# Dense products in Strassen's seven-product form for 2048 of 2304 tokens, all attention ahead of them, low weight halves on GpSimd and VectorE in turn

## The edit

The 160 attention steps that score and one more run first, in the way of the first 49 before: transposes on TensorE for all 32 heads, no float16 planes. The last six steps, which score nothing, stand among the first blocks of the dense part. During them GpSimd computes four sums of quadrants of each of layer 1's weights (one 128x512 sum per head; layer 2's follow during the dense part of layer 1) and stores them in HBM. 256 tokens go the plain way, in 64 blocks of 12 matmuls over 256 tokens. The other 2048 tokens go in 2 groups ("units") of 1024 per layer, each product of a 2x2 block matrix in seven products instead of eight, with the operand sums and the result sums of the Winograd form: per half of the hidden dimension 14 slots of the first product (G) and 14 of the second (Q), each of 12 matmuls over 512 columns. Sums of x and of g are made in place on VectorE, every operand is split on ScalarE (high) and VectorE (low), and results are added from PSUM into SBUF by ScalarE and VectorE. The low part of weight pieces with an even number stays on GpSimd, the odd ones go to VectorE. The factor s and the constant b of layer 1 move behind w_out. The diff, cut to its core:

```diff
+GROUP_ORDER = [1, 2, 3, 6, 7, 5, 4]
+INNER_ORDER = [1, 3, 2, 6, 7, 5, 4]
...
+HALF_ORDER = [("G", 0, 2), ("G", 0, 6), ("G", 0, 7), ("G", 0, 5), ("G", 1, 1), ("G", 0, 3), ("G", 0, 4),
+              ("G", 1, 2), ("G", 1, 6), ("G", 1, 7), ("G", 1, 5), ("Q", 0, 1), ("G", 1, 3), ("G", 1, 4),
+              ("Q", 1, 1), ("Q", 0, 3), ("Q", 1, 3), ("Q", 0, 2), ("Q", 1, 2), ("Q", 0, 6), ("Q", 1, 6),
+              ("Q", 0, 7), ("Q", 1, 7), ("Q", 0, 5), ("Q", 1, 5), ("NEXT", 0, 0), ("Q", 0, 4), ("Q", 1, 4)]
...
+def dense_slots():
+    slots = [("N", 0, k, 0) for k in range(32)]
+    for half in range(8):
+        if half % 4 == 0:
+            slots.append(("G", half, 0, 1))
+        for kind, of, p in HALF_ORDER:
+            if kind != "NEXT":
+                slots.append((kind, half, of, p))
+            elif half == 3:
+                slots.append(("N", 1, 0, 0))
+            elif half < 7:
+                slots.append(("G", half + 1, 0, 1))
+        if half == 3:
+            slots += [("N", 1, k, 0) for k in range(1, 32)]
+    return slots
...
+    TURNED = BH
...
+    FIRST = TILES + 1
+    LAST = TILES + NT + 2
+    TAIL_SLOTS = {2 * i + 1: FIRST + i for i in range(LAST - FIRST)}
...
+        def low_weights(eng, w):
+            eng.wait_ge(w_hi_done, w + 1)
+            hi = wh[:, w % RING, :, :].rearrange("p k n -> p (k n)").bitcast(F32)
+            return eng.tensor_tensor(wl[:, w % RING, :, :].rearrange("p k n -> p (k n)"), w_raw[:, w % RAW, :], hi,
+                                     ALU.subtract)
+        def pool_weights(pool, w):
+            if w < len(SLOTS) and w % 2 == 0:
+                low_weights(pool, w).then_inc(w_lo_pool, 1)
+        def dve_weights(dve, w):
+            if w < len(SLOTS) and w % 2 == 1:
+                low_weights(dve, w).then_inc(w_lo_dve, 1)
...
+        def pe_group(pe, half, of, p):
+            w = AT[("G", half, of, p)]
+            unit = half // 2
+            if half == 0 and of == 0 and p == 1:
+                pe.wait_ge(pt_lo_done, TILES)
+                pe.wait_ge(o_done, BH)
+            pe.wait_ge(xop_lo_done, xop_count(unit, p))
+            lo_ready(pe, w)
+            fresh = p in (1, 2, 7)
...
+                elif p == 2 and half and of == 0:
+                    pe.wait_ge(c21_done, pair(half - 1, 1, j))
+                elif p == 2 and half:
+                    pe.wait_ge(y_full[21], (half - 1) * 2 + j + 1)
+                elif p == 6:
+                    pe.wait_ge(snap_done[1], pair(half, of, j))
+                elif p == 7:
+                    pe.wait_ge(c11_done, pair(half, of, j))
+                elif p == 5:
+                    pe.wait_ge(snap_done[6], pair(half, of, j))
+                elif p == 3:
+                    pe.wait_ge(snap_done[5], pair(half, of, j))
+                elif p == 4:
+                    pe.wait_ge(c22_done, pair(half, of, j))
+                for k in range(2):
+                    hi, lo = wh[:, w % RING, 2 * j + k, :], wl[:, w % RING, 2 * j + k, :]
+                    pe.matmul(acc, hi, xop_h[:, p - 1, k, :], start=(k == 0 and fresh), stop=False,
+                              skip_group_check=not fresh)
+                    pe.matmul(acc, hi, xop_l[:, p - 1, k, :], start=False, stop=False, skip_group_check=not fresh)
+                    mm = pe.matmul(acc, lo, xop_h[:, p - 1, k, :], start=False, stop=(k == 1),
+                                   skip_group_check=not fresh)
+                mm.then_inc(visit_done, 1)
...
+            buf = gop_at(half, p) % 2
+            fresh = p in (1, 2, 3, 7)
+            for k in range(4):
+                if k % 2 == 0:
+                    pe.wait_ge(gop_lo_done, gop_count(half, p, k // 2))
+                hi, lo = wh[:, w % RING, k, :], wl[:, w % RING, k, :]
+                pe.matmul(acc, hi, gop_h[:, buf, k, :], start=(k == 0 and fresh), stop=False,
+                          skip_group_check=not fresh)
+                pe.matmul(acc, hi, gop_l[:, buf, k, :], start=False, stop=False, skip_group_check=not fresh)
+                mm = pe.matmul(acc, lo, gop_h[:, buf, k, :], start=False, stop=(k == 3), skip_group_check=not fresh)
+            mm.then_inc(visit_done, 1)
...
+        def act_snap(act, half, of, p):
+            quad = {1: 11, 6: 21, 5: 22}[p]
+            if half:
+                act.wait_ge(gop_lo_done, gop_count(half - 1, {1: 5, 6: 4, 5: 4}[p], of))
+            for j in range(2):
+                act.wait_ge(visit_done, visit(("G", half, of, p), j))
+                act.activation(g_raw[:, quads(quad), 2 * of + j, :], x_bank(half, of, j), ACT.Copy)\
+                    .then_inc(snap_done[p], 1)
...
+        def dve_hidden(dve, half, of, quad):
+            if half < 4:
+                return
+            for j in range(2):
+                home = g_raw[:, quads(quad), 2 * of + j, :]
+                dve.wait_ge(f_done, hid_count(half, of, quad, j))
+                source = x_bank(half, of, j) if quad == 12 else home
+                dve.tensor_tensor(home, source, t_buf[:, j, :], ALU.subtract).then_inc(g_done, 1)
+        def dve_c11(dve, half, of):
+            for j in range(2):
+                home = g_raw[:, quads(11), 2 * of + j, :]
+                dve.wait_ge(visit_done, visit(("G", half, of, 2), j))
+                dve.wait_ge(snap_done[1], pair(half, of, j))
+                dve.tensor_tensor(home, z_bank(half, of, j), home, ALU.add).then_inc(c11_done, 1)
...
+        def act_gop(act, half, p, c):
+            at = gop_at(half, p)
+            if at >= 2:
+                h, i = divmod(at - 2, 7)
+                act.wait_ge(visit_done, visit(("Q", h, 1, INNER_ORDER[i])))
+            if p in (1, 2, 3):
+                act.wait_ge(g_done, hid_count(half, c, GOP_QUAD[p], 1))
+            else:
+                act.wait_ge(gt_done, gt_count(half, p, c))
+            act.activation(gop_h[:, at % 2, 2 * c:2 * c + 2, :], g_tiles(GOP_QUAD[p], c), ACT.Copy)\
+                .then_inc(gop_hi_done, 1)
+        def dve_gop(dve, half, p, c):
+            buf = gop_at(half, p) % 2
+            part = slice(2 * c, 2 * c + 2)
+            dve.wait_ge(gop_hi_done, gop_count(half, p, c))
+            dve.tensor_tensor(gop_l[:, buf, part, :], g_tiles(GOP_QUAD[p], c), gop_h[:, buf, part, :].bitcast(F32),
+                              ALU.subtract).then_inc(gop_lo_done, 1)
+        def dve_gt(dve, half, p, c):
+            g11, g12, g21, g22 = (g_tiles(quad, c) for quad in (11, 12, 21, 22))
+            if p == 5:
+                dve.wait_ge(g_done, hid_count(half, c, 12, 1))
+                dve.wait_ge(gop_lo_done, gop_count(half, 1, c))
+                dve.tensor_tensor(g11, g12, g11, ALU.subtract).then_inc(gt_done, 1)
+            elif p == 7:
+                dve.wait_ge(g_done, hid_count(half, c, 22, 1))
+                dve.wait_ge(gt_done, gt_count(half, 5, c))
+                dve.tensor_tensor(g12, g22, g12, ALU.subtract).then_inc(gt_done, 1)
+            elif p == 6:
+                dve.wait_ge(gop_lo_done, gop_count(half, 3, c))
+                dve.wait_ge(gt_done, gt_count(half, 7, c))
+                dve.tensor_tensor(g22, g22, g11, ALU.subtract).then_inc(gt_done, 1)
+            else:
+                dve.wait_ge(gop_lo_done, gop_count(half, 2, c))
+                dve.wait_ge(gt_done, gt_count(half, 6, c))
+                dve.tensor_tensor(g21, g21, g22, ALU.subtract).then_inc(gt_done, 1)
...
+        def dve_add_y(dve, half, quad, m, source):
+            y = y_home(half, quad, m)
+            if half < 4:
+                return dve.scalar_tensor_tensor(out=y, in0=source, scalar=sb_c[:, 0:1], in1=y, op0=ALU.mult,
+                                                op1=ALU.add)
+            return dve.tensor_tensor(y, source, y, ALU.add)
...
+        def dve_xt(dve, unit, p):
+            if unit > 3:
+                return
+            x11, x12, x21, x22 = (x_tiles(unit, quad) for quad in (11, 12, 21, 22))
+            if p == 5:
+                dve.wait_ge(xop_lo_done, xop_count(unit, 1))
+                if unit < 2:
+                    dve.wait_ge(x_done, (3 + unit) * KD)
+                else:
...
+        def dve_inner(dve, half, m, p):
+            nxt = half // 2 + 1
+            if p == 1:
+                if m == 0:
+                    dve_hidden(dve, half, 1, 22)
+                else:
+                    dve_hidden(dve, half, 1, 21)
+                    dve_gt(dve, half, 5, 1)
+                    dve_gt(dve, half, 7, 0)
+                dve_y(dve, half, 11, m)
+            elif p == 3:
+                if m == 0:
+                    dve_gop(dve, half, 2, 0)
+                    dve_gop(dve, half, 2, 1)
+                    dve_gt(dve, half, 7, 1)
+                    dve_gt(dve, half, 6, 0)
+                else:
+                    dve_gt(dve, half, 6, 1)
+                dve_y(dve, half, 12, m)
+            elif p == 2:
+                if m == 0:
+                    dve_gop(dve, half, 6, 0)
```

(86 more changed lines are left out.)

1119 lines of the change are left out of this document (625 added, 494 removed).

## The program it belongs to

```python
# attention: q, k, v (4, 8, 576, 64)
scores = q @ k.T / sqrt(64) + bias        # bias (8, 576, 576) from a 32-wide relu net of log distances
attn = exp(scores - max); attn /= sum(attn) + 1e-9
x = (attn @ v) as (2304, 512)
# layer 1: w_in (512, 2048), w_out (2048, 512)
g = s * relu(x @ w_in) ** 2 + b
x = g @ w_out
# layer 2
h = x @ w2_in;  g = h - tanh(h)
out = g @ w2_out
```

## The kernel as it stood

| what | before |
|---|---|
| time, median of 3 runs | 1087.61 us (1086.62 to 1088.65) |
| the profiled execution: span | 1083.7 us |
| TensorE matmul busy | 1049.4 us (97%) |
| TensorE weight load busy | 910.9 us (84%) |
| VectorE busy | 625.6 us (58%) |
| ScalarE busy | 728.5 us (67%) |
| GpSimd busy | 705.3 us (65%) |
| granted TensorE clock | 1.000 |
| HBM read / written | 155.22 / 15.71 MB |
| chain of waits that ended last | PE 69%, ACT 14%, issue 7%, DVE 6%, POOL 2% |

### One profiled run, no edit

The page is one execution under the profiler, slowest core; times in us unless marked ns, Lnnn a source line. Parts: engine busy times, 40 slices in busy tenths (PEclk is TensorE's granted clock), DMA queues, the critical chain, the costliest instruction groups (busy, mean ns, idle before and its releaser), DMA issues.

```text
span 1083.7 us, 16943 instructions
## 1 busy us (share of the span) xinstructions
PE 1049.4 (97%) x5682; PEld 910.9 (84%) x5682; DVE 625.6 (58%) x1131; ACT 728.5 (67%) x1473; POOL 705.3 (65%) x670
## 2 busy tenths in 40 slices
PE   6689999999999999999999999999999999999998
PEld 2178888888888888888888888888888888999998
DVE  7978878656875575577747755761450451440640
ACT  8979888767777687677758766873553553552652
POOL 1057877777878688868777887766455455455553
PEclk9999999999999999999999999999999999999999
DMA  5788879898889788987997799754333333333331
GB/s 190 255 277 262 276 199 211 215 261 221 199 218 268 200 203 242 231 224 192 257 251 178 191 269 247 183 152 120 112 114 97 102 116 123 120 117 104 99 119 63
DMA packets 190673, 202.59 MB, mean 187 GB/s; under 512 B 131181, under 2 KB 135066, under 8 KB 190586
## 3 DMA queue, kind: packets, MB, share of 16 engines
q1 hardware_dynamic: 190442, 201.42, 68.3%
q10 hardware_dynamic: 144, 0.07, 0.0%
HBM read 155.22 MB, written 15.71 MB: 158 GB/s over the span
## 4 chain that ended last, share of the span: by engine, by line
PE 69%; ACT 14%; issue 7%; DVE 6%; POOL 2%; DMA 1%; DVEq 0%; SPq 0%; POOLq 0%; ACTq 0%
PE ps_f L991 19%; PE ps_f L993 19%; PE ps_f L992 19%; ACT x_raw L377 2%; DVE g_buf L1051 2%; PE ps_o L592 2%; ACT planes L688 2%; PE ps_s L636 2%; ACT gh L1004 2%; PE ps_o L595 2%; DVE g_buf L1054 2%; PE ps_s L637 1%; ACT ps_t L700 1%; ACT ps_s L700 1%; ACT stage L394 1%
## 5 line engine op out<-in xcount | busy, mean ns | idle before, releaser
L948 POOL TENSOR_TENSOR wl<-w_raw,wh 128x512 fp32r<-128x512 f32 x318 | 417.4, 1317 | 249.7 <-ACT wh L941 248.4
L991 PE MATMUL ps_f<-gh,wh 128*128 128x464 f32 (+1 forms) x640 | 242.8, 379 | 2.9 <-DVE g_buf L1051 2.3
L991 PE MATMUL ps_f<-xh,wh 128*128 128x464 f32 (+1 forms) x640 | 240.8, 376 | 2.1 <-DVE g_buf L1051 1.5
L993 PE MATMUL ps_f<-xh,wl 128*128 128x464 f32 (+1 forms) x640 | 237.4, 371 | 0.0
L992 PE MATMUL ps_f<-gl,wh 128*128 128x464 f32 (+1 forms) x640 | 237.3, 371 | 0.0
L992 PE MATMUL ps_f<-xl,wh 128*128 128x464 f32 (+1 forms) x640 | 237.1, 371 | 0.0
L993 PE MATMUL ps_f<-gh,wl 128*128 128x464 f32 (+1 forms) x640 | 237.1, 371 | 0.0
L941 ACT ACTIVATE wh<-w_raw 128x512 fp32r<-128x512 f32 x318 | 196.5, 623 | 48.9 <-PE ps_f L993 48.4
L991 PEld LDWEIGHTS ps_f<-gh,wh 128*128 128x128 f32 x640 | 120.8, 189 | 16.6 <-DVE g_buf L1051 3.4
L991 PEld LDWEIGHTS ps_f<-xh,wh 128*128 128x128 f32 x640 | 120.5, 188 | 15.7 <-DVE g_buf L1051 2.3
L993 PEld LDWEIGHTS ps_f<-xh,wl 128*128 128x128 f32 x640 | 120.1, 188 | 13.5
(11 more groups left out here) (129 smaller groups left out, 1703.9 us busy)
## 6 DMA issues: line engine op xcount, KB each, us to landing
w_raw<-in_w_out SPq DMA_DIRECT2D x80, 512.0 KB, 3.6
w_raw<-in_w_in SPq DMA_DIRECT2D x79, 512.0 KB, 3.6
bias_t<-bias_flat SPq DMA_DIRECT2D x128, 288.0 KB, 4.0
bias_flat<-stage SPq DMA_DIRECT2D x36, 295.5 KB, 2.3
k_raw<-in_kt SPq DMA_DIRECT2D x32, 288.0 KB, 4.0
q_raw<-in_qt SPq DMA_DIRECT2D x32, 288.0 KB, 3.6
v_raw<-in_vt SPq DMA_DIRECT2D x23, 288.0 KB, 3.3
bias_t<-bias_flat SPq DMA_DIRECT2D x31, 144.0 KB, 4.0
```

The costliest lines, as they stand in the source:

```text
L948: pool.tensor_tensor(wl[:, b % RING, :, :], raw_block(b), wh[:, b % RING, :, :].bitcast(F32), ALU.subtract).then_inc(w_lo_done, 1)
L991: pe.matmul(acc, hi, rhs_h[:, k0 + kk, 0:T], start=(first and kk == 0), stop=False)
L993: mm = pe.matmul(acc, lo, rhs_h[:, k0 + kk, 0:T], start=False, stop=(last and kk == 3))
```

## Measured

New time over old: 1.137, so slower.

| | before | after |
|---|---|---|
| time, median of 4 runs | 1087.11 us | 1235.78 us |
| ratio after / before | | 1.137 (95%: 1.134 to 1.140) |
| profiled execution, span | 1083.7 us | 1236.2 us |
| granted TensorE clock, mean | 1.000 | 0.956 |
| HBM read / written | 155.22 / 15.71 MB | 163.98 / 32.55 MB |

The change makes the kernel 148.7 us slower. The first parts of the page of the kernel after: busy time, then the span in 40 slices.

What follows compares the result with a forecast made beforehand. TensorE was taken to set the end: dense start 356 + dense matmuls 713 + 5 for six late steps = 1074 us; stalls of 30, 15 and 6 us brought it to 1125 us, range 1080 to 1165.

Steps and rivals of the forecast that it cites:

- three terms of the sum: Whole kernel: dense start at 356 us and stalls of 30, 15 and 6 us; clock and small gaps had no term.
- the dense start: Attention run alone first: 112 more steps of 1.86 us after the first 49 put the dense part's start at 356 us.
- the stalls: Dense part: 30 us at three odd halves, 15 us on 256-token blocks, 6 us on other waits and last stores.
- one was 12 us too large: Dense matmuls after the change: 624 + 89 = 713 us of TensorE time.
- The dense matmuls: Dense part: 2,688 matmuls of 512 columns and 768 of 256 take 713 us, against about 804 us before.
- Attention's cost beside dense work: Kernel before: the 23 heads beside dense work cost only 131 us of the old 935 us.
- the row from which the prediction took the engines' pace: Attention alone, before: TensorE shows 39.1 of 40 us, ScalarE 36.0, VectorE 35.3, so no faster pace was expected.
- the next half catches up on part: After an odd half's second products, with VectorE's 56 us beside TensorE's 39, the next half recovers part of the delay.
- even halves, with 37 us of VectorE's work in TensorE's 39: Second-product slots of even halves: VectorE's 37 us fit in TensorE's 39 us; no stall was put there.
- scaled the short one: VectorE's subtraction from two SBUF tiles: at least 0.62 us for 464 columns, 1.05 us median beside GpSimd, scaled to new sizes.

## Looking back

### Why the prediction was wrong

It forecast 1125 us (1080 to 1165) and the kernel took 1235.8. The direction was right; three terms of the sum were too small, by 119 us together (55 for the dense start, 38 for the stalls, 26 for the clock and small gaps, which had no term), and one was 12 us too large.

**The main cause of the outcome.** Attention was cheap where it stood. With the attention steps beside the dense work taken out of the kernel before, it took 955.7 instead of 1086.5 us: 131 us for 23 heads. Run first and alone, all 32 heads take 352 us of TensorE's time and 6 us of late steps, against 90 + 131 us before: 138 us more, of which 47 us go away with the new transfers of weight sums. Strassen's form cuts the dense matmuls from 802 to 701 us, but TensorE waits for 89 us in them, most of it for VectorE, which makes the operand sums and low parts (without the sums 31 us are left), and another 26 us go at half clock and in small gaps. 138 - 101 + 115 = 152 us, against a difference of 152.5 us between the two profiled spans.

**The dense matmuls: right.** The 713 us for 2,688 matmuls of 512 columns and 768 of 256 measured 701 us, since 512 columns came 0.227 us apart and not 0.232. The kernel before was put at 804 us and has 802.

**Attention's cost beside dense work: right.** It was read off as 131 us, and the kernel before without those steps gave 130.8.

**The dense start, 112 more steps of 1.86 us to 356 us: 55 us too early.** This is the first step that failed. It carried on the pace of the steps that ran alone before (9.3 us a head), which held without the new transfers. The change adds 1 MB of loads and 1 MB of stores of weight sums every four heads, and I left them out of the sum. Without these transfers (and the sums) attention took 305 us instead of 352 and the kernel 1191.8; cut into pieces of 256 KB, 327 and 1213.7; issued from a second queue, 349 and 1237.4. So the DMA engines had too little time to spare for them: between 90 and 130 us of the kernel before, the row from which the prediction took the engines' pace, their busy share was already 0.88 at 270 GB/s, and these two numbers were not read. The other 8 us remain without the transfers too (dense start at 363.8 us); there the last three heads come 12 to 18 us apart.

**The stalls in the dense part, 30 us at three odd halves, 15 us at the 256-token blocks and 6 us elsewhere: 89 us.** The second step that failed. VectorE's load was sized well: 56 us in the second products of an odd half was forecast, and 58 to 61 us were busy in halves 1 and 3. The wrong steps were that "the next half catches up on part" and that even halves, with 37 us of VectorE's work in TensorE's 39, would not stall. The even halves waited 6 and 7.5 us in layer 1 and 3 each in layer 2, the odd ones 15, 14, 10 and 5. The 256-token parts waited 8 and 12 us (15 forecast). An even half had 39 to 40 us of VectorE's work in layer 1, as much as TensorE's own matmuls there take (38 us). That it stalls for want of slack, an operand having two buffers and its chain of split, sum and split going through two engines, is my reading; no run tests it apart from the amount of work. With the sums of g and x left out on VectorE, the waits fell to 31 us and the kernel to 1158.4 us.

**GpSimd beside VectorE.** The prediction quoted both the stretched subtraction of 464 columns (1.05 us) and the shortest (0.62 us), and scaled the short one, which gives 1.37 us for 1024 columns. In the change it took 1.43 us, and 1.23 us with nothing of the weights on GpSimd, so little was lost by that. Putting all low weight parts on VectorE made the kernel 21 us faster, all on GpSimd 21 us slower.

**The clock: in no term.** TensorE spent 109 us at the lower level (1.2 GHz) while it had been at the upper one (2.4 GHz) all through before. Matmuls of 512 columns came 0.427 us apart there, and the dense ones at half clock cost about 19 us more than at full clock; the other 7 of the 26 us are small gaps. That is an upper bound of what the clock cost in the dense part: keeping TensorE busy with extra transposes in four of the long waits raised the clock from 0.96 to 0.99 around the first of them and left the dense part's length as it was (823 against 822 us), because TensorE then waited for VectorE. The Trainium skill, page "TensorE: Matmul & The Clock Gate", section "HAM oscillation — how this bites in real kernels", describes waits for data that make the clock fall and the work after them start slow; the trace shows this after a wait of 6.5 us, with the distances 0.43 and then 0.23 us. In attention the half clock fell away together with the transfers (48 to 3 us), and I can't say which share of the 47 us it was.

**What stays open.** Whether loads or stores of the sums weigh more was not tried, nor Strassen's form with attention left beside it. How much of the stalls comes from the amount of VectorE's work and how much from the chain of each operand is open too: moving two x sums and two splits to other slots left the time as it was (1232.0 us), and 97 us more of low weight parts on VectorE, with none on GpSimd, made the kernel faster.

### What to carry to other kernels

Before work is taken out of the shadow of a bound engine, price it as it stands there: here 5.7 us of TensorE a head beside dense matmuls, and 9.3 us alone. A form that saves matmuls but adds operand sums can move the bound to the engine that makes them; count that engine's work per stage, and allow for waits where it comes near the time that TensorE needs (here from 39 us of work beside 38 us of matmuls). Look up the DMA share of every stretch to which the change adds bytes, even when the transfers themselves have time to spare.

### What the runs showed of the hardware

- Subtractions from two SBUF tiles on VectorE (1024 columns) took 1.23, 1.43 and 1.65 us in the mean with none, half and all of the low weight parts on GpSimd; GpSimd's own (512 columns) 1.29 us in the median before, 1.52 us in the mean after.
- Moving 1 MB transfers from one queue to another left the loads beside them as late as before (attention 349 against 352 us).
- Full speed distances of fp32r matmuls: 0.210 us for 464 columns, 0.227 us for 512, 0.118 to 0.120 us for 256; at half clock 0.427 us for 512 and 0.214 us for 256.
